# A first layer over 256, 320 or 384 rows in the passes of a mixture of experts

**Profile.** The page is one execution under the profiler, slowest core; times in us unless marked ns, Lnnn a source line. Parts: engine busy times, 40 slices in busy tenths (PEclk is TensorE's granted clock), DMA queues, the critical chain, the costliest instruction groups (busy, mean ns, idle before and its releaser), DMA issues.

```text
span 400.0 us, 7934 instructions
## 1 busy us (share of the span) xinstructions
PE 382.5 (96%) x2766; PEld 331.2 (83%) x2766; DVE 253.0 (63%) x796; ACT 202.3 (51%) x535; POOL 144.1 (36%) x192
## 2 busy tenths in 40 slices
PE   7999999999999999999999999999999999999990
PEld 6688878887877677889999989989989899989970
DVE  6787777789988664877765555556767765441120
ACT  2977877886776623455634414434636544311100
POOL 7548988935742541232150022024042340020002
PEclk9999999999999999999999999999999999999996
DMA  8999999999731112787675355454777674010001
GB/s 166 192 293 214 257 214 233 242 256 227 152 70 40 43 33 63 208 284 252 212 239 177 137 187 186 151 157 147 260 225 228 202 222 155 0 54 16 2 2 70
DMA packets 81312, 64.67 MB, mean 162 GB/s; under 512 B 63982, under 2 KB 63982, under 8 KB 81264
## 3 DMA queue, kind: packets, MB, share of 16 engines
q1 hardware_dynamic: 73600, 52.19, 48.2%
q0 software_dynamic: 3840, 11.03, 8.7%
q10 hardware_dynamic: 3824, 0.80, 1.1%
HBM read 54.56 MB, written 11.02 MB: 164 GB/s over the span
## 4 chain that ended last, share of the span: by engine, by line
PE 86%; DVE 6%; SPq 3%; DMA 1%; issue 1%; POOL 1%; ACT 0%; DVEq 0%; POOLq 0%
PE ps L1466 57%; PE ps L1297 7%; PE ps L1324 7%; PE ps L1335 4%; PE ps L1269 4%; PE ps L1305 3%; PE ps L1459 3%; SPq L386 2%; DMA q_rows<-in_q 1%; DVE ps L905 1%; DVE probs L918 1%; POOL out L694 1%; PE ps L1381 0%; SPq L444 0%; PE ps L1341 0%
## 5 line engine op out<-in xcount | busy, mean ns | idle before, releaser
L1466 PE MATMUL ps<-rowsT_hi,weights_sb 128*128 128x256 f32 (+1 forms) x512 | 120.7, 313 | 0.7 <-DVE rowsT_lo L1156 0.7
L1466 PE MATMUL ps<-weights_sb,hiddenT 128*128 128x512 f32 x480 | 118.3, 392 | 0.8 <-DVE hiddenT L1173 0.8
L1466 PEld LDWEIGHTS ps<-weights_sb,hiddenT 128*128 128x128 f32 x480 | 88.1, 188 | 17.3 <-DVE hiddenT L1173 1.0
L1466 PEld LDWEIGHTS ps<-rowsT_hi,weights_sb 128*128 128x128 f32 x512 | 87.6, 188 | 2.2 <-DVE rowsT_lo L1156 1.2
L855 ACT ACTIVATE hiddenT<-ps 128x384 fp32r<-128x384 f32 (+1 forms) x64 | 30.6, 479 | 115.9 <-PE ps L1466 115.8
L1181 DVE TENSOR_TENSOR weights_sb<-raw,weights_sb 128x1024 fp32r<-128x1024 f32 x56 | 68.5, 1223 | 18.8 <-ACT weights_sb L843 18.8
L1466 PE MATMUL ps<-rowsT_lo,weights_sb 128*128 128x256 f32 (+1 forms) x256 | 79.0, 309 | 0.0
L1173 DVE SCALAR_TENSOR_TENSOR hiddenT<-ps,hiddenT 128x384 fp32r<-128x384 f32 (+1 forms) x64 | 34.5, 539 | 61.5 <-ACT hiddenT L855 61.5
L843 ACT ACTIVATE weights_sb<-raw 128x1024 fp32r<-128x1024 f32 x56 | 58.9, 1052 | 1.4 <-DMA raw<-in_moe_w 1.4
L680 POOL DMA_INDIRECT gathered<-x_rows,src_row x21 | 21.4, 1018 | 95.9 <-DVE weight_now L1167 91.3
L741 ACT ACTIVATE probs<-probs,mins 128x128 f32<-128x128 f32 x144 | 55.6, 393 | 0.2 <-DVE mins L918 0.2
(11 more groups left out here) (173 smaller groups left out, 499.0 us busy)
## 6 DMA issues: line engine op xcount, KB each, us to landing
raw<-in_moe_w SPq DMA_DIRECT2D x64, 512.0 KB, 4.4
q_rows<-in_q SPq DMA_DIRECT2D x16, 256.0 KB, 6.0
v_rows<-in_v SPq DMA_DIRECT2D x16, 256.0 KB, 5.8
x_rows<-x_sb SPq DMA_DIRECT2D x16, 256.0 KB, 4.9
k_rows<-in_k SPq DMA_DIRECT2D x14, 256.0 KB, 6.5
k_rows<-in_k ACTq DMA_DIRECT2D x2, 256.0 KB, 6.6
v_rows<-in_v SPq DMA_DIRECT2D x4, 128.0 KB, 4.9
v_front<-in_v SPq DMA_DIRECT2D x4, 128.0 KB, 6.2
```

Of the source, the lines that this page charges most:

```text
L1466: ins = te.matmul(dst, left[a], right[c], start=first and n == 0, stop=last and n == 2)
```

**Timings so far.**

| | before |
|---|---|
| time, median of 3 runs (lowest to highest) | 402.63 us (401.87 to 402.98) |
| time of the profiled execution | 401.73 us |
| its span | 400.0 us |
| TensorE matmul (PE) busy | 382.5 us, 96% |
| TensorE weight load (PEld) busy | 331.2 us, 83% |
| VectorE (DVE) busy | 253.0 us, 63% |
| ScalarE (ACT) busy | 202.3 us, 51% |
| GpSimd (POOL) busy | 144.1 us, 36% |
| chain that ended last: TensorE's share | 86% |
| of it the passes' matmuls (line 1466) | 57% |
| granted TensorE clock, mean | 0.992 |

**Reference program.**

```python
# q, k, v: (4, 8, 576, 64); scores masked to 0 <= i - j < 128, with a bias per head
x = softmax(q @ k.T / 8 + bias) @ v               # as rows: (2304, 512)
logits = x @ w_gate                               # 8 experts
expert = argmax(logits)                           # one expert for each row
gate = softmax(logits)[expert]
# disp[e]: the rows of expert e, in their order, at most 576
h = maximum(disp[e] @ w1[e], 0)                   # 512 -> 1024
y = h @ w2[e]                                     # 1024 -> 512
out[row] = gate[row] * y[expert[row], pos[row]]
```

**Change tried.** The register that told "third tile or not" now takes three values: 0 where the expert has at most 256 rows, 1 for 257 to 320, 2 for more. In each step of passes 1 to 7, TensorE has three written-out forms in place of two; the new one works on three tiles in the second layer and on 320 columns in the first. ScalarE's and VectorE's work on the bank keeps 384 columns. VectorE makes the register's value with one instruction more, from the counts in PSUM in place of the number of tiles.

```diff
-        hiddenT_ps = lambda c, size: ps[:, c % RINGED, 0:P * size]
+        hiddenT_ps = lambda c, tokens: ps[:, c % RINGED, 0:tokens]
...
-            vec.tensor_scalar(third_i[:, :], tiles_of[:, :], float(SIDE), None, ALU.is_ge).then_inc(sizes_ready, 1)
+            counts = late_ranks_ps[:, E * FULL:E * FULL + E]
+            link(vec.tensor_scalar(extra[:, :], counts, float(P * (SIDE - 1)), None, ALU.is_gt))
+            vec.scalar_tensor_tensor(out=third_i[:, :], in0=counts, scalar=float(P * (SIDE - 1) + HALF),
+                                     in1=extra[:, :], op0=ALU.is_gt, op1=ALU.add).then_inc(sizes_ready, 1)
             first_lower(1)
...
-            def first_layer(n, size, c):
+            def first_layer(n, tokens, c):
                 for d in range(DC):
-                    last = product(hiddenT_ps(c, size), [weights(parity(n), kind, F * d + P * c, P) for kind in (0, 1)],
-                                   [part[:, d, 0:P * size] for part in rowsT[parity(n)]], d == 0, d == DC - 1)
+                    last = product(hiddenT_ps(c, tokens), [weights(parity(n), kind, F * d + P * c, P) for kind in (0, 1)],
+                                   [part[:, d, 0:tokens] for part in rowsT[parity(n)]], d == 0, d == DC - 1)
                 last.then_inc(hidden_done, 1)
...
-            def step(n, size, c):
+            def step(n, size, c, spared=0):
 
                 if c < FC:
-                    first_layer(n, size, c)
+                    first_layer(n, P * size - spared, c)
...
-                        with pe.If(third > 0):
+                        with pe.If(third > 1):
                             step(n, SIDE, c)
+                        with pe.If(third < 2):
+                            with pe.If(third > 0):
+                                step(n, SIDE, c, HALF)
                         with pe.If(third < 1):
                             step(n, SIDE - 1, c)
...
-                third = pe.value_load(third_i[0:1, n:n + 1], min_val=0, max_val=1)
+                third = pe.value_load(third_i[0:1, n:n + 1], min_val=0, max_val=2)
```

More of the change, by code:

```diff
@@ L854, in relu @@
                 act.wait_ge(hidden_done, n * FC + c + 1)
-                nc.scalar.activation(hiddenT[0][c % RINGED][:, 0:P * size], hiddenT_ps(c, size),
+                nc.scalar.activation(hiddenT[0][c % RINGED][:, 0:P * size], hiddenT_ps(c, P * size),
                                      ACT.Relu).then_inc(hiddenT_hi, 1)
@@ L1172, in lower @@
                 dve.wait_ge(hiddenT_hi, n * FC + c + 1)
-                vec.scalar_tensor_tensor(out=hiddenT[1][c % RINGED][:, 0:P * size], in0=hiddenT_ps(c, size), scalar=0.0,
+                vec.scalar_tensor_tensor(out=hiddenT[1][c % RINGED][:, 0:P * size], in0=hiddenT_ps(c, P * size), scalar=0.0,
                                          in1=hiddenT[0][c % RINGED][:, 0:P * size].bitcast(F32),
```

**After the run.** Faster: a run takes 0.68% less time than it did.

The kernel takes 399.53 us (399.28 to 400.04) in place of 402.31 us for the kernel before beside it: 2.8 us less, a ratio of 0.9932 (95% interval 0.9916 to 0.9949). It is faster and inside the stated range, by 2.8 us where 4.8 us were forecast. The span of the profiled execution fell from 400.0 to 397.5 us.

What follows compares the result with a forecast made beforehand. TensorE was taken to bound the passes. From 402.63 us, two passes at about 2.5 us each save 5 us and VectorE's extra instruction gives back 0.2 us: 397.8 us, range 394.5 to 402.2 us.

Steps and rivals of the forecast that it cites:

- TensorE bounds the passes: Passes, 155.9 to 389.0 us: TensorE takes one matmul after another, and ScalarE, VectorE and weight loads should not take over.
- The idle time of some 4 us: TensorE's total idle time before the passes' matmuls, claimed to be only some 4 us in all.
- The price of a pass, about 2.5 us: First layer of a pass taking the new form: 96 matmuls, 26 ns per 64 columns, save about 2.5 us.
- The 149 ns forecast for 320 columns: First-layer matmuls of 320 columns: still set by streaming, near 149 ns each.
- Two passes take the form: Of four three-tile passes, two hold at most 320 rows, saving 5 us; one or three nearly as likely.
- VectorE's further instruction gives back 0.2 us: VectorE's extra instruction, ahead of the second half of the early tile's low parts, may give back 0.2 us.
- The way to a slower end: Branches and skipped third body: TensorE gaps, 0.1 us in each of 70 steps, about 407 us; slower chance 0.13.

**Why the prediction held in its direction, with a gain 1.7 times too large.**

**The main cause of the measured outcome.** One pass of the eight, pass 3 with 293 rows, takes the form with 320 columns, and its 96 first-layer matmuls are shorter by 28 ns each. The pass fell from 34.71 to 32.06 us in the traces, by 2.65 us; the kernel fell by 2.8 us, from 402.31 to 399.53. With the three forms kept and the new one set back to 384 columns the kernel took 402.48 us, as before; with all four passes of three tiles put into the short form (and the first layer of rows past 320 left out) it took 392.20 us, 10.1 us less; with the limit and the width at 344, where three passes take the form and each spares 40 columns, 397.71 us. The gain follows passes times columns: by the price of one pass these two kernels should have gained 10.6 and 5.1 us, and gained 10.1 and 4.6. Nothing shows that was given back.

**TensorE bounds the passes: right.** Before and after, its matmuls in the passes waited only 1.5 us, at two places in the first pass, and no other engine took over even where all four passes were shortened. The idle time of some 4 us that the prediction read was too much: its rows put the waits of the weight loads (1.2 and 1.0 us) together with those of the matmuls (0.7 and 0.8 us). Nothing else hung on it.

**The price of a pass, about 2.5 us: right, a little low.** It was read as 26 ns for 64 columns between matmuls of 384 and 512 columns; between 320 and 384 it is 28 ns (147 and 175 ns from start to start). The 149 ns forecast for 320 columns came out as 147, so the shorter matmuls were limited by their columns still.

**Two passes take the form: the term that was mis-sized.** The prediction took two of the four passes with three tiles, from the total of 2304 rows, and said that no row shows it. It is one: 64 high-half matmuls of 320 columns, one pass's worth. The other three have 328, 340 and 350 rows. With one pass the same sum gives 402.63 - 2.5 + 0.2 = 400.3 us, near the 399.53 measured. The two passes were a guess and called one; the stated range was wide enough for one pass, and so holds the result. The total alone left one, two or three open, and the reference's routing, counted once, would have settled it.

**VectorE's further instruction gives back 0.2 us: wrong, nothing.** It takes its time out of VectorE's wait for ScalarE, which shrank from 1.89 to 1.70 us.

**The way to a slower end, branches and a skipped third body showing as gaps of TensorE, priced at 7 us: not at three forms, but close.** The three forms with the new one at 384 columns left the time at 402.48 us, as before. One more form that is never taken took 3.3 us more than the change, two took 10.9 us more; the same two branches around a single instruction cost nothing (399.48 us). So the danger was real, but it comes with the code that is skipped and not with the number of branches, and three forms are the last that stay hidden in this kernel.

**What to carry to other kernels.**

When a branch on data spares work, the gain is the price of one case times the number of cases: read the price from the spacing of matmuls at two widths, and count the cases from the data, since the trace of the old kernel showed only which passes have a third tile. Here 64 columns of 384 were worth 28 ns a matmul and 2.65 us a pass. The limit sets both factors, so choose it from the counts: at 344 in place of 320, three passes took the short form in place of one, and the kernel took 397.71 us in place of 399.53. Written-out forms that are skipped were free here up to three and not from the fourth on: look for gaps ending in "issue" at the start of steps in the shortest passes before adding a further one.

**What the runs showed of the hardware.**

The gaps that came with four and five forms of a step are up to 1.3 and 2.2 us long. They stand only in the three passes over two tiles, ahead of 4 and 9 of the 24 steps there that have a first layer; such a step takes about 2.8 us with 12 matmuls of 256 columns and 6 of 512, against 4.2 us in a pass over three tiles. The packets of the queue for instructions rose from 42 with three forms to 52 and 61. That would fit code that has to be fetched before TensorE can go on, but it isn't shown: of the 13 gaps only 3 have a packet of that queue under way (each takes 0.9 to 1.9 us). Before the other 10 the last one had landed 0.1 to 2.0 us earlier, as it had before some steps without a gap. Why a gap stands at one step and not at the next, and whether the length of a jump or the amount of code in all counts, stays open.

The Trainium skill, Runtime: NRT & Kernel Launch, section "Instruction fetch mechanics", says that instructions are fetched ahead in sequence in blocks of 16 KiB, and that a branch to a target outside the blocks held stalls until it is fetched. The traces agree on the blocks: the queue's packets are 16 KB each. That the gaps are such stalls no run here shows.

140 further branches, two in each of 70 steps, left the time at 399.48 us against 399.53. The Trainium skill, Advanced Engine Details and Errata, section "Control Flow Timing", gives about 108 ns for a compare and branch. If that price is paid here, it lies wholly behind the matmuls.
